# Gate activations one block earlier, weight splits earlier, and two of them from VectorE to GpSimd

## What was changed

In the first stage, ScalarE's tanh of the output gates of quad k + 1 is put right behind the exponentials of quad k + 1; it stood at the end of the block of quad k + 1, and now stands one block ahead, before `w1_high`, `w3_split_high` and `product_hi` of block k. VectorE's low parts of pieces 0, 1 and 2 go to blocks 5, 6 and 7, to the end of the block, behind the gates and the split of w3; they stood in blocks 6 and 7 behind `weigh` and after the loop. In the body of chunk 0 the low parts of pieces 3 and 4 go from VectorE to GpSimd, behind its work for quads 1 and 2 of chunk 1.

```diff
-        early_hi = [[], [], [], [], [], [0], [1], [2]]
-        early_lo = [[], [], [], [], [], [], [0], [1]]
+        early_split = [[], [], [], [], [], [0], [1], [2]]
...
-        lo_beside1 = [[], [3, 4], [5, 6], [7], [8], [9], [10], []]
+        lo_beside1 = [[], [5], [6], [7], [8], [9], [10], []]
...
+        pool_beside1 = [[], [3], [4], [], [], [], [], []]
         pool_behind = [12, 13, 14, 16]
-        pool_pieces = pool_behind
+        pool_pieces = [n for beside in pool_beside1 for n in beside] + pool_behind
...
                 mask(1, k)
                 weigh_keys(1, k)
                 set_ones(1, k)
+                for n in pool_beside1[k]:
+                    piece_lo(pool, n)
...
             first_weights(0)
+            first_gate(0)
             for k in range(QUADS):
                 if k >= 1:
                     first_out(k - 1)
...
                 if k + 1 < QUADS:
                     first_weights(k + 1)
+                    first_gate(k + 1)
                 if k == 1:
                     w1_high(0)
...
                 if k in (4, 5, 6):
                     w3_split_high(k + 1)
-                first_gate(k)
-                for n in early_hi[k]:
+                for n in early_split[k]:
                     piece_hi(n)
...
                 if k >= 1:
                     weigh(0, k)
-                    for n in early_lo[k]:
-                        piece_lo(dve, n)
                     normaliser(0, k - 1)
                     gate_out(0, k - 1)
...
                     if k in (5, 6):
                         w3_split_low(k + 1)
-            piece_lo(dve, N_FIRST - 1)
+                    for n in early_split[k]:
+                        piece_lo(dve, n)
```

## The program it belongs to

```python
# attention: q, k, v, o_gate (4, 8, 768, 40); i_gate, f_gate (4, 8, 768); for every step t
m_new = max(f_gate[t] + m, i_gate[t])
f_stab, i_stab = exp(f_gate[t] + m - m_new), exp(i_gate[t] - m_new)
C = f_stab * C + i_stab * outer(v[t], k[t]);  n = f_stab * n + i_stab * k[t]
y[t] = sigmoid(o_gate[t]) * (C @ q[t]) / max(abs(n . q[t]), 1)
# block 1: w1, w2 (320, 1024), w3 (1024, 1024), w_out (1024, 320)
x = ((x @ w1) * (x @ w2)) @ w3 @ w_out
# block 2: w1, w2, w3 (320, 768), w_out (768, 320)
out = max(x @ w1, x @ w2, x @ w3) @ w_out
```

## The kernel as it stood

| | |
|---|---|
| median of 3 runs | 685.35 us (682.94 to 685.38) |
| profiled execution | 685.35 us, span 683.6 us |
| TensorE matmuls (PE) | 675.2 us busy, 99% of the span |
| VectorE (DVE) | 399.6 us, 58% |
| ScalarE (ACT) | 291.6 us, 43% |
| GpSimd (POOL) | 133.1 us, 19% |
| granted TensorE clock | 1.00 |

### Profiler output for the unedited kernel

How to read it: one execution, slowest core, us unless ns; L and a number is a source line. 1 busy time by engine, 2 the same in 40 slices (tenths; PEclk the granted TensorE clock), 3 DMA queues, 4 the chain that set the end, 5 groups by cost and what they waited for, 6 DMA issues and landing times.

```text
span 683.6 us, 10708 instructions
## 1 busy us (share of the span) xinstructions
PE 675.2 (99%) x3487; PEld 566.1 (83%) x3487; DVE 399.6 (58%) x857; ACT 291.6 (43%) x610; POOL 133.1 (19%) x161
## 2 busy tenths in 40 slices
PE   8999999999999999999999999999999999999997
PEld 6798888888888888888888888888888888888785
DVE  7589988744766724667743676753566743322423
ACT  1666766424555322645422665422645422222211
POOL 4433333330243200134200043200023100000000
PEclk9999999999999999999999999999999999999999
DMA  7888775261455210545410355410154100100001
GB/s 235 271 246 233 179 204 162 60 172 39 120 133 153 70 38 1 143 125 123 117 38 0 97 130 145 126 38 0 57 139 124 45 0 1 39 0 1 0 1 38
DMA packets 39078, 65.71 MB, mean 96 GB/s; under 512 B 4180, under 2 KB 21908, under 8 KB 39044
## 3 DMA queue, kind: packets, MB, share of 16 engines
q1 hardware_dynamic: 38532, 64.57, 34.7%
q10 hardware_dynamic: 512, 0.70, 0.3%
HBM read 58.00 MB, written 4.03 MB: 91 GB/s over the span
## 4 chain that ended last, share of the span: by engine, by line
PE 96%; DMA 2%; DVE 1%; ACT 0%; issue 0%; SPq 0%; DVEq 0%; ACTq 0%
PE ring L579 56%; PE acc L579 24%; PE ybank L579 10%; PE sbank L579 3%; DMA qk_s<-in_qkT 1%; PE tbank L579 1%; PE tbank L686 1%; DMA w1o_raw<-in_wout 1%; DVE gm L1201 0%; DVE hid L1220 0%; ACT gm L882 0%; SPq L372 0%; DVEq L73 0%; ACT left L882 0%; ACT stage L882 0%
## 5 line engine op out<-in xcount | busy, mean ns | idle before, releaser
L579 PE MATMUL ring<-x1T,mx_hi 128*128 128x512 f32 x432 | 152.7, 394 | 0.5 <-ACT left L882 0.5
L579 PE MATMUL ring<-xT,ab_hi 128*128 128x512 f32 x384 | 136.6, 396 | 0.0
L535 POOL TENSOR_TENSOR decay_s<-decay_s,causal 128x512 f32<-128x512 f32 x41 | 54.4, 1328 | 345.5 <-DMA qk_s<-in_qkT 334.6
L882 ACT ACTIVATE gm<-hid 128x512 fp32r<-128x512 f32 x84 | 53.1, 632 | 160.1 <-DVE hid L1220 123.5
L579 PE MATMUL acc<-gm,wp 128*128 128x512 f32 x384 | 96.9, 395 | 0.0
L579 PEld LDWEIGHTS ring<-x1T,mx_hi 128*128 128x128 f32 x432 | 81.1, 188 | 18.5 <-ACT left L882 0.9
L882 ACT ACTIVATE left<-ring 128x512 f32<-128x512 f32 x84 | 50.0, 595 | 90.8 <-PE ring L579 90.7
L1201 DVE TENSOR_TENSOR gm<-hid,gm 128x512 fp32r<-128x512 f32 x84 | 59.5, 708 | 47.1 <-ACT gm L882 47.1
L579 PEld LDWEIGHTS acc<-gm,wp 128*128 128x128 f32 x384 | 71.7, 188 | 16.0
L579 PEld LDWEIGHTS ring<-xT,ab_hi 128*128 128x128 f32 x384 | 72.2, 188 | 14.8 <-DVE hid L1208 0.3
L579 PE MATMUL ring<-x1T,mx_lo 128*128 128x512 f32 x216 | 84.1, 389 | 0.0
(11 more groups left out here) (165 smaller groups left out, 952.6 us busy)
## 6 DMA issues: line engine op xcount, KB each, us to landing
qk_s<-in_qkT SPq DMA_DIRECT2D x40, 480.0 KB
decay_s<-phi_d SPq DMA_DIRECT2D x41, 256.0 KB, 4.4
kg_s<-in_kg SPq DMA_DIRECT2D x40, 160.0 KB, 5.5
vn_s<-in_vn SPq DMA_DIRECT2D x48, 84.0 KB, 2.0
w_raw<-in_w3T SPq DMA_DIRECT2D x7, 512.0 KB, 5.7
out_y<-stage SPq DMA_DIRECT2D x11, 256.0 KB, 2.2
c_st<-c_part SPq DMA_DIRECT2D x24, 105.0 KB
stage<-in_wmax SPq DMA_DIRECT2D x6, 384.0 KB, 4.1
```

What stands on the lines that cost most here:

```text
L535: pool.tensor_tensor(d4, d4, causal[:].unsqueeze(1).broadcast_to([P, HQ, L]), ALU.add).then_inc(s["masked"], 1)
L579: return pe.matmul(o, l, r, start=start, stop=stop)
L882: return act.activation(o, i, ACT.Copy)
```

## Timing with the edit

Run time went up by 0.54%.

| | before | after |
|---|---|---|
| median of 8 runs each | 684.8 us (682.94 to 685.68) | 687.87 us (685.99 to 690.12) |
| ratio, after to before | | 1.0054, 95% interval 1.0033 to 1.0076 |
| profiled execution (span) | 685.35 us (683.6 us) | 687.37 us (685.6 us) |
| TensorE matmuls busy | 675.2 us | 675.6 us |

The account below looks back on a forecast made before the run. The prediction took TensorE to bound the kernel and summed 685.35 - 0.6 (row waits won back) + 1.3 (later weighting of quads 6 and 7) to about 686.0 us, range 682.9 to 688.4.

Parts of the forecast that it names:

- the net loss of the first stage: Late first stage: 0.6 us won back from row waits against 1.3 us lost to the later weighting, net 0.7 us.
- the cost of GpSimd's part: Body of chunk 0: GpSimd, busy 3.61 us of 10, has room for two low parts; no cost was counted.
- both waits for query and key rows can go, for at most 1.04 us: Late first stage: an earlier tanh frees the gate buffer, key loads go sooner, TensorE's waits of 0.64 and 0.40 us shrink.
- the credit of 0.6 us: Late first stage: time subtracted from 685.35 us for earlier query and key rows, out of at most 1.04 us.
- ScalarE would stand from about 42 to 46 us: First stage, quad 6: the early tanh waits for its load ahead of the w3 split, which ends near 47 us.
- VectorE would then do both low parts: First stage: low parts of w3 and piece 0, about 1.2 us each, precede quad 6's weighting; TensorE loses about 1.1 us.
- the move to GpSimd is free: Body of chunk 0: TensorE has no idle time, so relieving VectorE gains nothing, and GpSimd has room for two low parts.
- the spread of the three runs: Whole kernel: three runs spread over 2.4 us, said to be more than either the gain or the loss.
- the effects as they were forecast, 0.6 and 1.3 us: First stage: 0.6 us gained by earlier query and key rows, 1.3 us lost by the later weighting of quads 6 and 7.

## Review

### Why the prediction was right in its main mechanism and wrong in its size

The step that failed is the size of the net loss of the first stage, put at 0.7 us where the medians show about 2; a second term, the cost of GpSimd's part, was put at nothing. The main cause of the measured time: in the first stage, where TensorE has almost no idle time, ScalarE's tanh of the output gates was put one block ahead of the w3 split, and there it waits for a load that has not landed. In the trace of the kernel after, ScalarE stood 2.66 us for the keys and gates of quad 5 and 3.95 us for those of quad 6. The split of w3, its low part, the low part of weight piece 0 (1.22 us) and the weighting of quad 6 then follow in one chain, and TensorE waits 0.71 us for the split and 0.97 us for the weighting. The numbers that show it: with the tanh and the low parts of pieces 0 to 2 early, and nothing moved to GpSimd, the kernel took 686.42 us against 684.45 (ratio 1.0038, 1.0023 to 1.0052); with the tanh of quads 5, 6 and 7 then put back behind the w3 split it took 684.61 us against 684.80 (ratio 0.9999, 0.9982 to 1.0015). In the traces, TensorE took 5.62 us from the scores of quad 6 to those of quad 7 in the first of these kernels and 3.82 us in the second. The whole change took 687.87 us against 684.8 (1.0054, 1.0033 to 1.0076).

- **That both waits for query and key rows can go, for at most 1.04 us**: right in the trace. The scores of quad 6 began at 45.33 instead of 46.37 us, 1.04 us earlier, and neither wait is left. But the credit of 0.6 us in the sum was taken from one trace. Two kernels with the same first stage as the kernel before, which differ from it only in the body of chunk 0, show no such wait at all, and a third shows 0.5 us: the wait that could be won back is often not there. The credit was also partly counted twice: the delay was measured from the start of quad 6's attention at 49.11 us, which already lay behind the first wait of 0.64 us, so only the second, of 0.40 us, was left to win beside it. This is one mis-sized term.
- **That ScalarE would stand from about 42 to 46 us, that VectorE would then do both low parts, and that the attention of quad 6 would start near 50.2 us**: right. ScalarE stood until 45.70 us, and the attention started at 50.12 instead of 49.11.
- **The net of the first stage, +0.7 us**: right for that one profiled execution (transposes 0.72 us later), too small for the runs. Without GpSimd's part the medians differ by 1.97 us. The loss was set against a trace of before that had the row waits in it; against a first stage without them it is larger. The first stage, from the scores of quad 1 to the first transposes, took 38.68, 39.09, 40.14 and 40.36 us in the four traces with the old order, and 40.73 and 41.15 us in the two with all tanh and low parts early. In between lie 39.77 us with the tanh alone early, 39.79 and 39.57 us with the tanh of quads 6 and 7, or 5 to 7, put back, and 39.09 us with the low parts alone early. The trace that the forecast started from has the longest first stage of the four.
- **That the move to GpSimd is free, because GpSimd was busy only 3.61 us of 10**: this step fails in the trace. GpSimd had the time, but its two subtractions (2.43 and 2.42 us) held up VectorE's subtractions of the queries, which took 2.42 and 1.87 us instead of 0.69 and 0.78, and 1.31 us were lost between 57 and 85 us. How much it costs on average is open: moved alone, the two low parts gave 684.94 us against 684.45 (ratio 1.0011, 0.9994 to 1.0028), and the ratio of the whole change overlaps that of the change without them. The trace has a new wait there, of 0.46 us, for the rows of the state, and one of 0.35 us for VectorE's `k_st`, which stood behind the held-up `q_st`. From the first transposes to the third group of `acc` matmuls it took 28.00 us; 27.61 us with the two low parts alone moved, 26.83 us with the change but the tanh of quads 6 and 7 put back; and 26.28 to 26.80 us in the six traces without GpSimd's subtractions or added reads. What delays the rows of the state was not tried.
- **The forecast of about 686.0 us, within 0.5% with a chance of 0.89**: the direction was right, the size was not. The median of the kernel after lies 3.07 us above that of before where 0.65 us was forecast, and at a ratio of 1.0054 it is just outside half a per cent, for which the chance given was 0.07. It lies inside the stated range of 682.9 to 688.4 us.
- **That the spread of the three runs was larger than either effect**: true for the effects as they were forecast, 0.6 and 1.3 us, and misleading: the spread does not hide the loss in a median. The fastest of 12 runs with both parts early took 685.81 us, the fastest of 35 runs of before 682.82.

A lower clock goes with the longest executions, and the forecast had no term for it. Of the 25 executions on record of the kernel after, 6 have a mean granted clock of 0.997 or less, with times from 687.88 to 691.95 us; of 81 of the kernel before, on three chips, only 2 have (687.97 and 687.21 us). It is not the main cause of the loss: the 15 of the kernel after with 0.999 or more have a median of 687.63 us, those of the kernel before 684.39 to 684.69 us. Whether TensorE's longer waits bring the clock down was not tried.

What stays open: how the first-stage loss divides between the tanh and the low parts. The tanh alone gave 685.39 us against 684.54 (1.0019, 1.0000 to 1.0037), the low parts alone 685.57 (1.0011, 0.9992 to 1.0030); a sum of 0.30% and a loss of 0.38% for both together can't be told apart at this spread. The 1.1 us by which the whole change lost more than the change without GpSimd's part (3.07 against 1.97 us) is not resolved either: their intervals overlap. With the whole change and only the tanh of quads 6 and 7 put back the kernel took 686.63 us against 684.54 (1.0028, 1.0009 to 1.0047); the tanh of quad 5 still waited 1.88 us there.

### What to carry to other kernels

Before an operation is moved forward on an engine that works in order, compare the place it goes to with the landing time of what it reads, and follow what stands behind it: here a tanh of 0.3 us, of no hurry itself, carried the landing time of its load into the split of a weight and from there into TensorE. Two moves that cost little each can join into one chain, so look at what the one puts behind the wait of the other. A small wait of the bounding engine in one trace is not yet a gain: see in several traces whether it is always there.

### What the runs showed of the hardware

- VectorE's subtraction of two SBUF inputs took 2.42 and 1.87 us beside two GpSimd subtractions, 1.87 us beside a spare GpSimd addition that reads SBUF, and 0.69 us beside a GpSimd memset; at the same place in the kernel before, with GpSimd idle, it took 0.69 us. In the kernel after it started at 68.40 us and ended at 70.82, GpSimd's ran from 67.84 to 70.27 us. In all five such pairs VectorE's ended 0.54 to 0.56 us after GpSimd's, as if it took up its work when GpSimd's was over. The Trainium skill, "SBUF — State Buffer", section "Who interferes with whom", states that a VectorE instruction with two SBUF inputs contends with a GpSimd instruction that reads SBUF, not with one that only writes it. These traces agree, with 1.87 against 0.69 us.
- With the two added GpSimd reads, TensorE waited from 67.7 to 69.5 us in the profiled execution, and from about 70.4 to 77.2 us its granted clock read 0.50, the lower of its two levels (1.2 GHz). It was busy again from 69.5 us on. The two stretches from one group of scores to the next that hold the wait and the low clock took 10.17 and 10.15 us, against 7.80 and 7.57 us in the kernel before.
- The start of the kernel differs between executions by nearly as much as the change costs. The scores of quad 1 began anywhere from 15.38 to 18.06 us in the ten traces, the same work ahead of them. In the late ones the first matmuls of w3 @ w_out ran at about half the pace for longer:

```profile
8.53 2.34 PE L581 MATMUL ring<-w1o_raw,w_raw 128*128 128x320 f32 x4
```

This is the change without GpSimd's part; the same four matmuls took 1.24 us in the kernel before, with a recorded granted clock of 1.00 in both. Why the pace rises earlier in one execution than in another was not tried.
